# q times the k-by-v block from fp32r high and low parts, k's fold a slot sooner, two buffers of g

### What is the reference?

```python
q_s = exp(q - max(q, -1)); q_s /= sum(q_s, -1) + 1e-9      # over head_dim
k_s = exp(k - max(k, 2));  k_s /= sum(k_s, 2) + 1e-9       # over seq
kv  = einsum('bhsd,bhse->bhde', k_s, v)                    # 64 x 64 a head
x   = einsum('bhsd,bhde->bhse', q_s, kv)                   # then (4608, 512)
h = x @ w_in;  x = (h - tanh(h)) @ w_out                   # 512 -> 2048 -> 512
# each row goes to the one of 8 experts with the highest cosine to its embedding
out[mask] = gate[mask] * (relu(x[mask] @ w1[e]) @ w2[e])   # 512 -> 1024 -> 512
```

### What does the change do?

From unit 4 on, ScalarE's copies of q transposed and of the block are made as fp32r high parts, VectorE subtracts them from PSUM for low parts (`qT_lo`, `kvb_lo`), and each half of `q @ kv` is three fp32r matmuls in place of one in plain fp32. Units 0 to 3 keep plain fp32. In the steady part the scaled copy of `kvb` moves from VectorE to ScalarE. VectorE's fold of k is a slot sooner. g_hi and g_lo have two buffers in place of three. In the last stage, the first copy and scaling of tile 0's last rows come ahead of the rest of the table. The index changes from `% 3` to `% 2` and the new semaphores are left out below.

```diff
@@ -97,11 +97,12 @@
         "qmax:0 kT:0 qmax:1 kT:1 qsum:0 kT:2 row:0 qmax:2 row:1 qsum:1 qmax:3 kv:0 kT:3 kv:1 qsum:2 row:2 "
-        "qsum:3 row:3 kv:2 qmax:4 out:0 out:1 wi:0 kv:3 qsum:4 kT:4 out:2 out:3 row:4 wi:1 wo:0 kv:4 chunk:0 "
-        "qmax:5 chunk:1 out:4 wi:2 chunk:2 kT:5 wo:1 qsum:5 row:5 chunk:3 qmax:6 chunk:4 wi:3 wo:2 chunk:5 "
-        "kv:5 qsum:6 qmax:7 chunk:6 out:5 wi:4 wo:3 chunk:7 kT:6 row:6 chunk:8 wi:5 wo:4 kv:6 wo:5 chunk:9 "
-        "wi:6 chunk:10 wo:6 out:6 wi:7 chunk:11 kT:7 qsum:7 row:7 emb:0 chunk:12 kv:7 chunk:13 emb:1 chunk:14 "
-        "out:7 wo:7 chunk:15 emb:2 chunk:16"),
+        "qsum:3 row:3 kv:2 qmax:4 out:0 out:1 wi:0 kv:3 qsum:4 kT:4 out:2 out:3 row:4 qa:4 wi:1 wo:0 kv:4 "
+        "chunk:0 kvlo:4 qb:4 qmax:5 chunk:1 out:4 wi:2 chunk:2 kT:5 wo:1 qsum:5 row:5 chunk:3 qmax:6 chunk:4 "
+        "qa:5 wi:3 wo:2 chunk:5 qb:5 kv:5 qsum:6 kvlo:5 qmax:7 chunk:6 out:5 wi:4 wo:3 chunk:7 kT:6 row:6 "
+        "chunk:8 wi:5 wo:4 qa:6 kv:6 wo:5 chunk:9 kvlo:6 qb:6 wi:6 chunk:10 wo:6 out:6 wi:7 chunk:11 kT:7 "
+        "qsum:7 row:7 emb:0 chunk:12 kv:7 chunk:13 kvlo:7 qa:7 emb:1 chunk:14 qb:7 out:7 wo:7 chunk:15 emb:2 "
+        "chunk:16"),
     POOL=order(
@@ -110,8 +111,9 @@
     PE=(("kT", -4), ("row", -3), ("qa", -2), ("qb", -1), ("kv", -1), ("outa", 0), ("outb", 1)),
-    ACT=(("qexp", -4), ("row", -2), ("qa", -2), ("qb", -1), ("outa", 0), ("outb", 1)),
-    DVE=(("kT", -4), ("outa", 0), ("outb", 1), ("qsum", -4), ("row", -3), ("qmax", -7), ("kv", -1), ("kfold", -5)),
+    ACT=(("qexp", -4), ("row", -2), ("qa", -2), ("qb", -1), ("kv", -1), ("outa", 0), ("outb", 1)),
+    DVE=(("kT", -4), ("outa", 0), ("outb", 1), ("qsum", -4), ("row", -3), ("qmax", -7), ("kfold", -6), ("qa", -2),
+         ("qb", -1), ("kv", -1), ("kvlo", -1)),
     POOL=(("qmax", -5), ("qsum", -3)))
@@ -175,12 +177,12 @@
     g_at = at[0]
-    g_hi, g_lo = sb("g_hi", [P, 3, BLK], F32R), sb("g_lo", [P, 3, BLK], F32R)
+    g_hi, g_lo = sb("g_hi", [P, 2, BLK], F32R), sb("g_lo", [P, 2, BLK], F32R)
     th = sb("th", [P, BLK], F32)
...
     big = sb("big", [P, BLK], BF16)
-    qT = sb("qT", [P, S], F32)
-    kvb = sb("kvb", [P, 2, P], F32)
+    qT, qT_lo = sb("qT", [P, S], F32R), sb("qT_lo", [P, S], F32R)
+    kvb, kvb_lo = sb("kvb", [P, 2, P], F32R), sb("kvb_lo", [P, 2, P], F32R)
     kfold = sb("kfold", [SP, P], F32)
@@ -308,12 +310,13 @@
         if not isinstance(u, int) or u == 0 or u >= UPB:
-            return (q_sb[:, par], k_sb[:, par], v_sb[:, par], kvb[:, par], qT, kfold, qmax, qrec,
+            kv_, q_T = (kvb2[:, 0], qT0[:]) if opens(u) else (kvb[:, par], qT[:])
+            return (q_sb[:, par], k_sb[:, par], v_sb[:, par], kv_, q_T, kfold, qmax, qrec,
                     kmax, krec, A, Bk)
...
         if u == 1:
-            return (q_sb[:, 1], k_sb[:, 1], v_sb[:, 1], kvb[:, 1], *side[0], *banks)
-        return (qkv2[0][:, 0, u - 2], qkv2[0][:, 1, u - 2], qkv2[1][:, u - 2], kvb2[:, u - 2], *side[u - 1], *banks)
+            return (q_sb[:, 1], k_sb[:, 1], v_sb[:, 1], kvb2[:, 1], *side[0], *banks)
+        return (qkv2[0][:, 0, u - 2], qkv2[0][:, 1, u - 2], qkv2[1][:, u - 2], kvb2[:, u], *side[u - 1], *banks)
@@ -697,7 +702,7 @@
                 else:
-                    pe.wait_ge(qTb_copied, u)
+                    pe.wait_ge(qTb_lo, u)
                 nc.tensor.transpose(bankB[:, 0:SP], kfold_[:], ident[0:SP, 0:SP]).then_inc(kmaxT_ready, 1)
@@ -709,6 +714,7 @@
                 pe.wait_ge(qTa_copied, u + 1)
+                pe.wait_ge(qTa_lo, u + 1)
                 for r in range(3):
@@ -724,12 +730,22 @@
                 pe.wait_ge(kvb_ready, u + 1)
                 pe.wait_ge(qTa_copied, u + 1)
-                mm(bankA[:, 0:HALF], kv_, qT_[:, 0:HALF], start=True, stop=True).then_inc(oa_ready, 1)
+                pe.wait_ge(qTa_lo, u + 1)
+                if opens(u):
+                    last = mm(bankA[:, 0:HALF], kv_, qT_[:, 0:HALF], start=True, stop=True)
+                else:
+                    last = split3(bankA[:, 0:HALF], kv_, kvb_lo[:, par], qT_[:, 0:HALF], qT_lo[:, 0:HALF], True, True)
+                last.then_inc(oa_ready, 1)
             if what in ("outb", "out"):
                 pe.wait_ge(qTb_copied, u + 1)
+                pe.wait_ge(qTb_lo, u + 1)
                 if t not in (None, 11):
                     pe.wait_ge(kmax_done, u + 2)
-                mm(bankB[:, 0:HALF], kv_, qT_[:, HALF:S], start=True, stop=True).then_inc(ob_ready, 1)
+                if opens(u):
+                    last = mm(bankB[:, 0:HALF], kv_, qT_[:, HALF:S], start=True, stop=True)
+                else:
+                    last = split3(bankB[:, 0:HALF], kv_, kvb_lo[:, par], qT_[:, HALF:S], qT_lo[:, HALF:S], True, True)
+                last.then_inc(ob_ready, 1)
@@ -935,8 +952,8 @@
                 act.wait_ge(g_ready, done(m, s, -1))
-                act.wait_ge(l2_done, done(m, s, -4))
-                nc.scalar.copy(g_hi[:, (s - 1) % 3], gs[:, (s - 1) % 2]).then_inc(ghi_ready, 1)
+                act.wait_ge(l2_done, done(m, s, -3))
+                nc.scalar.copy(g_hi[:, (s - 1) % 2], gs[:, (s - 1) % 2]).then_inc(ghi_ready, 1)
             if within(m, s):
@@ -950,7 +967,7 @@
                     a = slice(h * HD, (h + 1) * HD)
                     last = fn(kv_[a, a], bankA[a, 0:HD], ACT.Copy, scale=krec_[a, 1:2])
-                last.then_inc(kvb_ready, 1)
+                last.then_inc(kvb_ready if opens(u) else kvhi_ready, 1)
             elif what == "qa":
@@ -1077,6 +1094,7 @@
             relu(0, fc)
+        rest_across(0)
         act.wait_ge(tab_ready, 1)
@@ -1092,7 +1110,8 @@
                     next_w1(n)
-                rest_across(n)
+                if n > 0:
+                    rest_across(n)
                 if n + 1 < TILES:
@@ -1170,13 +1191,20 @@
                 dve.wait_ge(kv_step, u * 2 + 1)
                 V.reciprocal(krec_[:, 1:2], krec_[:, 0:1]).then_inc(kv_step, 1)
-                if t is None:
-                    return
+            elif what == "kvlo":
                 dve.wait_ge(kv_step, u * 2 + 2)
+                dve.wait_ge(kvhi_ready, u + 1)
                 for h in range(2):
                     a = slice(h * HD, (h + 1) * HD)
-                    last = V.tensor_scalar(kv_[a, a], bankA[a, 0:HD], krec_[a, 1:2], None, ALU.mult)
+                    last = V.scalar_tensor_tensor(kvb_lo[a, par, a], bankA[a, 0:HD], krec_[a, 1:2],
+                                                  kv_[a, a].bitcast(F32), ALU.mult, ALU.subtract)
                 last.then_inc(kvb_ready, 1)
+            elif what == "qa":
+                dve.wait_ge(qTa_copied, u + 1)
+                V.tensor_tensor(qT_lo[:, 0:HALF], bankB[:, 0:HALF], qT_[:, 0:HALF].bitcast(F32), ALU.subtract).then_inc(qTa_lo, 1)
+            elif what == "qb":
+                dve.wait_ge(qTb_copied, u + 1)
+                V.tensor_tensor(qT_lo[:, HALF:S], bankB[:, 0:HALF], qT_[:, HALF:S].bitcast(F32), ALU.subtract).then_inc(qTb_lo, 1)
             if what in ("outa", "out"):
@@ -1252,13 +1280,15 @@
-        V.memset(kvb[:], 0.0)
-        V.memset(kvb2[:], 0.0)
+        V.memset(kvb2[:], 0.0).then_inc(kv_zeroed, 1)
         for h in range(2):
...
         V.memset(v_sb[:, :, :, VW - 1:VW], 1.0).then_inc(zeroed, 1)
+        dve.wait_ge(kv_zeroed, 1)
+        V.tensor_copy(kvb[:], kvb2[:, 0:2])
+        V.tensor_copy(kvb_lo[:], kvb2[:, 0:2])
@@ -1474,6 +1504,7 @@
         link(V.tensor_reduce(turns[:], picks[:], axis=AX.X, op=ALU.add))
+        scaled(0, 0)
         V.tensor_tensor(apart[:, 0:E1], end_v[:, 1:E], end_v[:, 0:E1], ALU.subtract).then_inc(tab_step, 1)
@@ -1545,7 +1576,7 @@
                     next_w1(n)
-                for i in range(GROUPS - 1):
+                for i in range(0 if n else 1, GROUPS - 1):
                     scaled(n, i)
```

More of the change, by code:

```diff
@@ L213, in build @@
     qkv2 = sb("qkv2", [SP, 2, 2, R, 2 * HD], F32), sb("v2", [SP, 2, R, VW], F32)
-    kvb2 = sb("kvb2", [P, 2, P], F32)
+    kvb2, qT0 = sb("kvb2", [P, UPB, P], F32), sb("qT0", [P, S], F32)
     side = [(sb(f"qT{i}", [P, S], F32), sb(f"kfold{i}", [SP, P], F32),
@@ L348, in build @@
         sem(x) for x in ("oa_ready", "ob_ready", "xhi_a", "xhi_b", "xlo_a", "xlo_b"))
+    kv_zeroed, kvhi_ready, qTa_lo, qTb_lo = sem("kv_zeroed"), sem("kvhi_ready"), sem("qTa_lo"), sem("qTb_lo")
     h_ready, u_ready, s_ready, big_ready, poly_step, diff_done, poly_ready, g_ready = (
@@ L654, in second_product @@
                     t = slice(g * P, (g + 1) * P)
-                    mm(y_ps[g], g_hi[:, s % 3, t], wo_hi[:, c], start=False, stop=False)
-                    mm(y_ps[g], g_hi[:, s % 3, t], wo_lo[:, c], start=False, stop=False)
+                    mm(y_ps[g], g_hi[:, s % 2, t], wo_hi[:, c], start=False, stop=False)
+                    mm(y_ps[g], g_hi[:, s % 2, t], wo_lo[:, c], start=False, stop=False)
                 pe.wait_ge(glo_ready, done(m, s))
@@ L659, in second_product @@
                     t = slice(g * P, (g + 1) * P)
```

(13 more changed lines are left out.)

### What does the profiler show before the change?

The page is one execution under the profiler, slowest core; times in us unless marked ns, Lnnn a source line. Parts: engine busy times, 40 slices in busy tenths (PEclk is TensorE's granted clock), DMA queues, the critical chain, the costliest instruction groups (busy, mean ns, idle before and its releaser), DMA issues.

```text
span 1396.1 us, 24172 instructions
## 1 busy us (share of the span) xinstructions
PE 1378.9 (99%) x8496; PEld 1229.0 (88%) x8496; DVE 916.0 (66%) x1850; ACT 736.7 (53%) x1584; POOL 395.7 (28%) x348
## 2 busy tenths in 40 slices
PE   7999999999999999999999999999999999999998
PEld 5888888888888888888888888889898898898996
DVE  7996788887688888668888766677433323442341
ACT  5876576665667676666667665665122222231230
POOL 4422253533244353325344232321201101001001
PEclk9999999999999999999999999999999999999999
DMA  9639021221002221101212000302513213431101
GB/s 239 168 72 298 1 64 37 74 52 49 2 24 52 52 67 34 50 1 49 52 49 52 1 24 1 118 1 84 204 42 129 80 49 123 147 110 37 45 24 37
DMA packets 132041, 97.49 MB, mean 70 GB/s; under 512 B 106809, under 2 KB 112697, under 8 KB 131649
## 3 DMA queue, kind: packets, MB, share of 16 engines
q1 hardware_dynamic: 125936, 76.83, 19.9%
q0 software_dynamic: 5824, 18.92, 3.6%
q10 hardware_dynamic: 144, 0.07, 0.0%
HBM read 76.88 MB, written 28.39 MB: 75 GB/s over the span
## 4 chain that ended last, share of the span: by engine, by line
PE 95%; DVE 3%; ACT 1%; issue 0%; DMA 0%; POOL 0%; SPq 0%; ACTq 0%; POOLq 0%; DVEq 0%
PE ps L627 23%; PE ps L628 23%; PE ps L629 23%; PE ps L845 15%; PE ps L721 2%; PE ps L743 1%; PE ps L727 1%; PE ps L820 1%; PE ps L732 1%; PE ps L865 1%; PE ps L864 1%; PE ps L763 1%; PE ps L713 1%; PE ps L684 0%; DMA q_sb<-q 0%
## 5 line engine op out<-in xcount | busy, mean ns | idle before, releaser
L1567 POOL TENSOR_TENSOR g_lo<-gs,g_hi 128x384 fp32r<-128x384 f32 x191 | 194.7, 1019 | 566.7 <-ACT g_hi L939 566.6
L627 PE MATMUL ps<-x_hi,wi_hi 128*128 128x384 f32 x768 | 277.6, 361 | 0.0
L628 PE MATMUL ps<-x_lo,wi_hi 128*128 128x384 f32 x768 | 259.9, 338 | 0.0
L629 PE MATMUL ps<-x_hi,wi_lo 128*128 128x384 f32 x768 | 259.8, 338 | 0.0
L927 ACT ACTIVATE usq<-ps 128x384 f32<-128x384 f32 x192 | 94.2, 490 | 281.3 <-PE ps L629 280.7
L628 PE MATMUL ps<-wo_lo,g_hi 128*128 128x512 f32 x570 | 226.6, 398 | 0.0
L627 PE MATMUL ps<-wo_hi,g_hi 128*128 128x512 f32 x570 | 225.4, 395 | 0.0
L629 PE MATMUL ps<-wo_hi,g_lo 128*128 128x512 f32 x570 | 224.9, 395 | 0.0
L1117 DVE SCALAR_TENSOR_TENSOR gs<-gs,ps 128x384 f32<-128x384 f32 x192 | 105.7, 551 | 142.2 <-ACT gs L934 140.8
L1120 DVE TENSOR_TENSOR gs<-gs,usq 128x384 f32<-128x384 f32 x192 | 171.9, 895 | 0.0
L627 PEld LDWEIGHTS ps<-x_hi,wi_hi 128*128 128x128 f32 x768 | 144.2, 188 | 5.9 <-issue 0.2
(11 more groups left out here) (251 smaller groups left out, 2538.5 us busy)
## 6 DMA issues: line engine op xcount, KB each, us to landing
w_raw<-w SPq DMA_DIRECT2D x10, 2048.0 KB, 8.7
scratch<-pad_d SPq DMA_DIRECT2D x8, 1156.5 KB, 17.7
v_sb<-v SPq DMA_DIRECT2D x60, 144.0 KB, 3.3
xrow<-scratch SPq DMA_DIRECT2D x8, 1028.0 KB, 5.4
k_sb<-k SPq DMA_DIRECT2D x56, 144.0 KB, 3.3
q_sb<-q SPq DMA_DIRECT2D x56, 144.0 KB, 3.0
in_raw<-w_in SPq DMA_DIRECT2D x8, 512.0 KB, 5.9
out_raw<-w_out SPq DMA_DIRECT2D x8, 512.0 KB, 6.2
```

Source lines behind the costliest of these rows:

```text
L627: mm(out_, a_hi, b_hi, start=first, stop=False)
L628: mm(out_, a_hi, b_lo, start=False, stop=False)
L629: return mm(out_, a_lo, b_hi, start=False, stop=last)
L1567: G.tensor_tensor(g_lo[:, (s - 1) % 3], gs[:, (s - 1) % 2], g_hi[:, (s - 1) % 3].bitcast(F32), ALU.subtract).then_inc(glo_ready, 1)
```

### How fast was the old version?

| what | value |
|---|---|
| median time | 1398.02 us |
| the profiled execution: time, span | 1397.93 us, 1396.1 us |
| PE (TensorE) busy | 1378.9 us (99%) |
| DVE (VectorE) busy | 916.0 us (66%) |
| ACT (ScalarE) busy | 736.7 us (53%) |
| POOL (GpSimd) busy | 395.7 us (28%) |
| chain of waits, share of PE | 95% |
| granted TensorE clock | 0.999 |
| `q @ kv`, L727 and L732, plain fp32 128x288 | 64 + 64 records, 22.6 + 21.8 us busy |
| DVE x_lo, L1182, 128x288 from PSUM, mean | 445 ns |
| DVE copy of `kvb`, L1178, 64x64, mean (x48) | 283 ns |
| ACT copy of `kvb`, L952, 64x64, median (x16) | 309 ns |
| DVE fold of k, L1147, 96x768, mean | 1537 ns |

### Did it help?

New time over old: 1.0098, so slower.

The changed kernel took 1411.6 us (the median of four executions: 1411.27, 1411.32, 1411.94 and a disturbed one of 4726.66 us, which is left out of what follows; the median of the other three is 1411.3) against 1398.15 us before: a ratio of 1.0098 with a 95% interval of 1.0083 to 1.0112, so 13.5 us slower by the medians. I had predicted 1392.8 us and "faster".

What follows compares the result with a forecast made beforehand. TensorE was taken to bound the kernel where the change acts: 1398.0 - 5.5 (product) - 1.2 (last stage) + 1.0 (startup) = 1392.3, plus half a microsecond for stray waits. Forecast 1392.8 us, range 1389.5 to 1397.5.

Steps and rivals of the forecast that it cites:

- TensorE bounds where the change acts: 200 to 900 us: TensorE busy all 700 us, VectorE 552.65; cheaper q-by-block product saves about 0.10 us per half, 5.5 in all.
- About 22 us over 24 units against the 147 us it has free there: Steady part, 200 to 900 us: VectorE's added subtractions, 0.9 us a unit, fit into its free time.
- even out the slots: Steady part, VectorE's queue: moving the fold of k evens out the slots; no size given.
- I take 1 us of it as new waiting of TensorE: Startup, both engines full: VectorE gains about 1.5 us for each of three or four units; 1 us reaches TensorE.
- The two buffers of g cost nothing: Buffers of g: each is freed by a product done before the preceding one starts, so no cost.
- The last stage's wait of 1.2 us: Last stage: putting the scaling earlier takes away a wait of 1.2 us.
- The other side that I named: Startup limited by VectorE, 6 us added; fp32r matmuls stay 0.16 us, saving only 1; about 1402 us; chance of slower 0.11.

### Why was the prediction wrong?

The prediction said: TensorE bounds the kernel, the product of q with the block gets 0.10 us cheaper for each of 56 halves (5.5 us), the last stage loses a wait of 1.2 us, the startup gains 1 us of waiting, so 1392.8 us with half a microsecond for stray waits. Measured were 1411.6 us. The main cause is that VectorE, with the low parts added to its queue, comes too late for TensorE in the stretches that hold attention, and TensorE waits. In the profile 12.4 us of waits, 11 in number, are before the turning (transposing) of q's second half, up to 2.75 us each, and 2.7 us are before the product itself. Compared at equal chunks of the dense stage, the startup (to the end of chunk 14, with units 4 to 7) is 7.9 us longer and the steady part (chunks 15 to 191, with units 8 to 31) 5.5 us. With units 4 to 7 plain the startup's loss fell by 7.5 us, and with VectorE's queue reordered the steady part became 9.9 us shorter.

**TensorE bounds where the change acts: right for the kernel before, and the saving came.** Three fp32r matmuls of 288 columns stand 0.13 us apart and cost 0.40 us. With the fold of k put back and VectorE's idle time filled, the steady part had no wait of TensorE and was 4.4 us shorter for 24 units, 0.18 us a unit against the 0.20 forecast.

**"About 22 us over 24 units against the 147 us it has free there": this is the step that failed for the steady part.** Three things were wrong with it. First, the free time was an average over 200 to 900 us, and attention stands in only a part of the slots: in the kernel before VectorE was busy for 71 us from 300 to 400 us and for 87 us from 400 to 500 us. Where attention stands it runs back to back: in the changed kernel it did not idle for another engine from 415.4 to 427.2 us. Idle subtractions on the kernel before show how uneven its room was: 1.35 us of them a unit (32.3 us) cost 1.5 us in all, 2.1 us a unit (50.0 us) cost 8.0 us. Second, the change adds more than work. VectorE makes a reciprocal, ScalarE copies the block, VectorE subtracts from that copy: it stands idle for 0.78 us a unit (18.7 us over 24), which appears in no busy share. I had counted 0.9 us a unit; queue and idle time together are 1.7 us. Third, the fold a slot sooner did not even out the slots, as I wrote; it put 1.5 us ahead of the low part that TensorE asks for first. Moving it back took 4.8 us off the steady part, and filling the idle time with it and the second low part another 5.1, each read from one trace (5.9 and 2.9 us by the medians). Neither the order of fold and low part within the slot (1412.4 us with the low part first) nor half of the idle time filled (1412.3 us) helped alone. Why the fold's slot matters and its order within the slot does not is argued and not shown: VectorE was late for other steps too. In the kernel before, where q and the block have no low parts, the fold's new slot costs nothing (1397.9 us).

**"I take 1 us of it as new waiting of TensorE": the startup's term was mis-sized; it measured 7.9 us.** With the low parts of units 4 to 7 left out (those units plain) the startup lost 0.4 us and the kernel took 1403.5 us. I had seen that VectorE is full there, and had priced only its work: idle subtractions at the same places cost 2.2 us, twice my 1. What I had left out is the new round trip. TensorE turns q's first half, ScalarE copies it, VectorE subtracts, and only then may TensorE turn the second half into the same PSUM bank. The order was written for the trip without VectorE. From 53.6 us TensorE stood for 2.75 us, since VectorE had a whole chunk's steps ahead of the subtraction, and the clock dropped behind it. That drop is the smaller part: in an execution with the same wait and no drop the startup lost 6.4 us. Reordering took the wait away, but the startup still lost 5.1 us, so how much of it an order can win stays open.

**The two buffers of g cost nothing: right.** Alone on the kernel before they gave 1398.05 against 1397.81 us, and 0.0 us in the steady part.

**The last stage's wait of 1.2 us: right in mechanism, hidden in the total.** In the two traces with the early scaling and no drop of the clock there the last stage is 1.5 us shorter, and the early scaling alone gave 1396.3 us against 1397.8, which its interval (0.9984 to 1.0003) does not tell from nothing. The profiled execution of the change had such a drop (clock 0.97 from 950 to 1000 us) and came out at +0.2 us.

**The other side that I named** was VectorE as the limit of the whole startup and fp32r matmuls of 288 columns held at 0.16 us by their weight loads, 1402 us. The first half was near in kind, the second did not occur (they stand 0.13 us apart), and the steady part's waits were in neither account.

The losses are separate: with units 4 to 7 plain, and in the steady part the fold put back into the filled idle time, the kernel took 1392.6 us (ratio 0.9969, 0.9958 to 0.9980). That this is nearly the 1392.8 us forecast for the change is luck: this kernel saves on 24 units and not on 28 (4.4 us), its startup loses 0.3 us and not 1, and the rest of the 5.3 us lies within the scatter of the first chunk and the clock.

### What carries over to other kernels?

Read the room of a helping engine from the stretch in which the new work falls, in-order idle time included, and not from a share over hundreds of microseconds; a dose of idle instructions measures it, if their own duration is read from the trace. Here the first 32.3 us cost 1.5 us and the next 17.7 us cost 6.5. When a result gets a second reader before its buffer comes free, follow the whole round trip from the bottleneck engine back to itself, since that is where the wait will stand. When a step must wait on another engine's answer, put independent work of at least that length between: here 0.78 us a unit, filled with a reduction that had to run anyway, was worth 5.1 us over 24 units in the traces, about as much as moving that reduction back.

### What did the runs show of the hardware?

- A stretch of 2.75 us in which TensorE waited was followed by 3.4 us at 1.2 GHz, with matmuls of 384 columns 0.32 us apart instead of 0.18. Of the five profiled executions with this wait (2.73 to 2.75 us) in four the clock fell at the end of it, and in one it stayed at 2.4 GHz; its startup was 1.5 us shorter. The Trainium skill, "TensorE: Matmul & The Clock Gate", section "HAM oscillation — how this bites in real kernels", describes such a case: gaps of TensorE, there waits for DMA, bring the low clock, and half of the time spent in it is lost. The traces are near for the cost, 1.3 to 1.5 us of 3.4, but here the same gap did not bring it every time.
- A drop of the clock of the same length (double in one) began between 966 and 986 us, after the change from the dense to the last stage, in 10 of the 15 profiled executions, of kernels with and without the early scaling; TensorE did not wait ahead of it. The kernel before had none in its own. It costs 1.5 us and blurs whatever is worth as much there. What brings it was not tried.
- VectorE's product of two SBUF tiles (128x384, gs and usq) took 0.55 us with no GpSimd subtraction beside it and 1.14 us when it began while one was running. Both rows stand in the timeline after; over the whole trace after, the 12 with no such neighbour took 0.54 to 0.55 us and the 179 that began beside one 0.54 to 1.24 us, with a median of 0.93:

```profile
424.19 0.55 DVE L1141 TENSOR_TENSOR gs<-gs,usq 128x384 f32<-128x384 f32 x1
...
427.41 1.46 POOL L1606 TENSOR_TENSOR q_sb<-q_sb,qmax 96x768 f32<-96x768 f32 x1
...
428.15 1.14 DVE L1141 TENSOR_TENSOR gs<-gs,usq 128x384 f32<-128x384 f32 x1
```

  The Trainium skill, "SBUF — State Buffer", section "Summary: rules for kernel authors", says that when VectorE's operation has two SBUF inputs and GpSimd's reads SBUF, the second to start waits for the first. The trace fits this: the slow one began while GpSimd's operation was running. It makes VectorE's steps uneven, and may be one reason why its average is a poor measure of its room; no run here took it apart.
